# Head-pair and token-unit loops of an attention and feed-forward kernel: unrolled code replaced by loops with a register counter

### What does this kernel compute?

```python
def _attn_ref(q, k, v):                       # (4, 8, 576, 64) each
    q_rot, k_rot = (rotate(q), rotate(k))
    scores = 1.0 / np.sqrt(D) * np.matmul(q_rot, k_rot.transpose(0, 1, 3, 2))
    scores = scores - np.max(scores, axis=-1, keepdims=True)
    attn = np.exp(scores)
    attn = attn / (np.sum(attn, axis=-1, keepdims=True) + 1e-09)
    return np.matmul(attn, v).astype(np.float32)

def _moe_ref(x, w_in, w_out):                 # (2304, 512), (512, 2048), (2048, 512)
    h = x @ w_in
    g = h - np.tanh(h)
    return (g @ w_out).astype(np.float32)

def _moe2_ref(x, w_in, w_out):
    h = x @ w_in
    g = h * (1.0 / (1.0 + np.exp(-1.702 * h)))
    return (g @ w_out).astype(np.float32)

x = attn_out.transpose(0, 2, 1, 3).reshape(B * S, H * D)
x = _moe_ref(x=x, **moe_kwargs)
return _moe2_ref(x=x, **moe2_kwargs)
```

### Which lines change?

On TensorE, ScalarE and VectorE, pairs 1 to 14 become a loop of 7 passes with two pairs in its body, and units 1 to 4 of each layer a loop of 2 passes with two units in its body; the first and the last pair and unit stay outside. SyncE loops over pairs 1 to 12 in 6 passes, GpSimd likewise. Inside the loops, the pair or unit number is an expression of the engine's register `g`, and so are the wait values and DRAM addresses that are derived from it. The order of the steps and the work of each are unchanged. SyncE's unit loop stays a Python loop.

```diff
         def pair_loop(engine, body):
-            for pair in range(PAIRS):
-                body(pair, pair % 2)
+            body(0, 0)
+            with engine.Fori(0, (PAIRS - 2) // 2) as g:
+                body(g * 2 + 1, 1)
+                body(g * 2 + 2, 0)
+            body(PAIRS - 1, (PAIRS - 1) % 2)
...
         def unit_loop(engine, m, body):
-            for u in range(UNITS):
-                body(m, u, u % 2)
+            body(m, 0, 0)
+            with engine.Fori(0, (UNITS - 2) // 2) as g:
+                body(m, g * 2 + 1, 1)
+                body(m, g * 2 + 2, 0)
+            body(m, UNITS - 1, 1)
...
-            for pair in range(PAIRS - 2):
-                body(pair, pair % 2)
+            body(0, 0)
+            with sp.Fori(0, (PAIRS - 4) // 2) as g:
+                body(g * 2 + 1, 1)
+                body(g * 2 + 2, 0)
+            body(PAIRS - 3, 1)
...
-            for pair in range(PAIRS):
+            body(0, 0)
+            with pool.Fori(0, (PAIRS - 4) // 2) as g:
+                body(g * 2 + 1, 1)
+                body(g * 2 + 2, 0)
+            for pair in range(PAIRS - 3, PAIRS):
                 body(pair, pair % 2)
```

### What did one profiled run look like?

The page is one execution under the profiler, slowest core; times in us unless marked ns, Lnnn a source line. Parts: engine busy times, 40 slices in busy tenths (PEclk is TensorE's granted clock), DMA queues, the critical chain, the costliest instruction groups (busy, mean ns, idle before and its releaser), DMA issues.

```text
span 1206.1 us, 17105 instructions
## 1 busy us (share of the span) xinstructions
PE 1141.5 (95%) x6640; PEld 1064.5 (88%) x6640; DVE 603.8 (50%) x1045; ACT 582.7 (48%) x1259; POOL 235.0 (19%) x227
## 2 busy tenths in 40 slices
PE   3889989989988999999999999999999999999998
PEld 3787878878877999999999999999999999999997
DVE  5888888888888563333223332346432232323222
ACT  3888888888888553223223222345322232222222
POOL 7476676666632000000000000000000000000000
PEclk9989999998999999999999999999999999999999
DMA  4223232222341442000000000034200000000000
GB/s 129 64 66 99 60 80 82 77 79 67 92 136 47 127 134 91 27 27 8 19 27 27 27 27 27 27 93 127 69 1 27 27 27 27 27 27 1 27 1 27
DMA packets 58640, 65.72 MB, mean 54 GB/s; under 512 B 9920, under 2 KB 47808, under 8 KB 58560
## 3 DMA queue, kind: packets, MB, share of 16 engines
q1 hardware_dynamic: 58560, 64.63, 17.9%
HBM read 41.03 MB, written 14.16 MB: 46 GB/s over the span
## 4 chain that ended last, share of the span: by engine, by line
PE 79%; ACT 11%; DVE 8%; issue 1%; DMA 1%; SPq 0%; POOL 0%; DVEq 0%; ACTq 0%; POOLq 0%
PE PS L579 33%; PE PS L599 16%; PE PS L596 16%; PE PS L521 4%; PE PS L502 4%; PE PS L534 4%; ACT probs L638 3%; DVE pt_lo L814 2%; ACT pt_hi L647 2%; DVE q_st L824 2%; ACT k_st L658 2%; ACT other_y L669 2%; ACT x_pair L668 2%; DVE neg_max L806 1%; PE PS L487 1%
## 5 line engine op out<-in xcount | busy, mean ns | idle before, releaser
L579 PE MATMUL PS<-x_hi,w_parts 128*128 128x384 f32 x1536 | 422.8, 336 | 0.0
L910 DVE TENSOR_TENSOR g_raw<-PS,act_t 128x384 f32<-128x384 f32 x192 | 107.0, 557 | 393.9 <-ACT act_t L734 202.4
L579 PEld LDWEIGHTS PS<-x_hi,w_parts 128*128 128x128 f32 x1536 | 280.6, 188 | 4.2
L579 PE MATMUL PS<-x_lo,w_parts 128*128 128x384 f32 x768 | 257.2, 335 | 0.0
L596 PE MATMUL PS<-g_hi,w_parts 128*128 128x384 f32 x768 | 210.3, 334 | 0.4 <-DVE x_out L851 0.4
L599 PE MATMUL PS<-w_parts,g_hi 128*128 128x512 f32 x576 | 195.2, 393 | 1.0 <-DVE y_sb L925 0.8
L915 DVE TENSOR_TENSOR g_lo<-g_raw,g_hi 128x384 fp32r<-128x384 f32 x192 | 107.2, 558 | 113.6 <-ACT g_hi L741 113.6
L741 ACT ACTIVATE g_hi<-g_raw 128x384 fp32r<-128x384 f32 x192 | 100.8, 525 | 123.1 <-DVE g_raw L910 121.6
L734 ACT ACTIVATE act_t<-PS 128x384 f32<-128x384 f32 x96 | 47.2, 492 | 212.7 <-PE PS L579 212.7
L579 PEld LDWEIGHTS PS<-x_lo,w_parts 128*128 128x128 f32 x768 | 144.1, 188 | 4.1
L732 ACT ACTIVATE act_t<-PS 128x384 f32<-128x384 f32 x96 | 47.2, 492 | 206.8 <-PE PS L579 206.8
(11 more groups left out here) (76 smaller groups left out, 1302.2 us busy)
## 6 DMA issues: line engine op xcount, KB each, us to landing
k_sw<-k_st SPq DMA_DIRECT2D x32, 288.0 KB, 3.8
x_raw<-x_scratch SPq DMA_DIRECT2D x12, 768.0 KB, 4.5
raw_w<-moe_w_in_dram SPq DMA_DIRECT2D x32, 256.0 KB, 3.0
raw_w<-moe_w_out_dram SPq DMA_DIRECT2D x32, 256.0 KB, 3.4
x_scratch<-x_out SPq DMA_DIRECT2D x16, 288.0 KB, 2.2
x_scratch<-y_sb SPq DMA_DIRECT2D x6, 768.0 KB, 5.4
raw_k<-k_dram SPq DMA_DIRECT2D x16, 256.0 KB, 2.9
raw_q<-q_dram SPq DMA_DIRECT2D x16, 256.0 KB, 3.1
```

The costliest lines, as they stand in the source:

```text
L579: last = nc.tensor.matmul(h_banks[j % 2], w_parts[:, j, w, c * P:(c + 1) * P], x[par][:, c, :], start=(c == 0 and w == 0 and x is x_hi), s ...
L910: nc.vector.tensor_tensor(g_raw[:, j % 2, :], h_banks[j % 2], act_t[:, j % 2, :], ALU.subtract if m == 0 else ALU.mult).then_inc(g_done, 1)
```

### How fast was the old version?

| | |
|---|---|
| time, median of 3 runs | 1207.86 us (1207.85 to 1209.08) |
| time of the profiled execution | 1207.85 us |
| span of the profile | 1206.1 us |
| instructions | 17105 |
| PE busy | 1141.5 us (95%) |
| DVE busy | 603.8 us (50%) |
| ACT busy | 582.7 us (48%) |
| POOL busy | 235.0 us (19%) |
| attention | 0 to about 400 us |
| feed-forward layers | about 400 to 1206 us |

### What was expected?

Attention was taken as bound by PE, ACT and DVE together, the layers by PE. Jumps of 17 us in attention and 1.4 us in the layers plus 2 us arithmetic gave 20 us, from 1207.9 to 1228 us, range 1208 to 1256.

### Faster or slower?

Run time went up by 0.8%.

The kernel with the loops took 1218.07 us (median, 1216.74 to 1219.3) against 1207.86 us (1207.85 to 1209.08): ratio 1.008, 95% interval 1.0063 to 1.0095. It is 10.2 us slower; 20 us slower was forecast.

A forecast was written before the change was run, and what follows sets the result against it.

The forecast's parts named there:

- What bounds the kernel: Attention: PE, ACT and DVE all nearly always busy, any pause reaches the end; feed-forward layers: PE alone, shorter ACT or DVE pauses vanish.
- Little to win from smaller code: Whole kernel: straight-line code costs almost nothing, since "issue" is only 1% of the chain, 12 us at most.
- Jumps back, 6 passes at 2.9 us = 17 us: Attention: one shared pause of the engines per pass, priced like a 32 KB load from issue to landing, 17 us slower.
- way to the other side: Jumps hidden by queued instructions or targets still held, a third of 12 us issue recovered: 1204 us; faster given 0.1.
- Jumps in the layers, 1.4 us: Feed-forward layers: one jump each, 2.9 us less ACT's 2.2 us wait leaves 0.7 us each, 1.4 us slower.
- Register arithmetic, 0.15 us per pair, 2 us in all: Loop counters make wait values and DMA addresses register arithmetic, mostly hidden: 0.15 us per pair over 14 pairs, 2 us slower.
- The clock: Upward risk: the granted clock, 0.95 in attention against 1.00 in the layers, may fall in the jumps' pauses; no separate chance.

### Why the direction was right and the size was not

The kernel with the loops took 1218.07 us against 1207.86 us, 10.2 us more, where 20 were forecast. The main cause is TensorE's granted clock, not the loops' own work. With the loops, the clock fell to its lower level in every pair, 16 times in attention where it had fallen 9 times. When 14 transposes per pair that nobody reads filled TensorE's idle stretch in both kernels, the clock stayed at its full level (0 and 1 falls), and the looped kernel was only 2.4 us slower than the unrolled one (1205.76 against 1203.35 us); on the same chip, unfilled, it was 8.5 us slower (1217.15 against 1208.68 us). So 6.1 of 8.5 us hang on the falls and 2.4 us are the loops themselves. Between the profiled filled executions the looped one was 2.4 us late near the end of attention; past the single fall of the unrolled one it was 1.1 us late, and 0.8 us came on behind the last tile, so without any fall the loops cost about 3 us (an estimate: 2.4 and 0.8).

The same kernel shows the clock's part as well. Four executions of the full change took 1219.1 and 1219.2 us at a mean granted clock of 0.978, and 1215.0 and 1215.2 us at 0.981 and 0.980. Of sixteen of the kernel before on that chip, the three at 0.984 took 1209.8 to 1210.03 us and the eight at 0.987 took 1207.65 to 1208.83 us.

- **What bounds the kernel.** The prediction said that a pause of any engine in attention reaches the end and that in the feed-forward layers short pauses vanish. This was right: the same instruction was 10.47 us late at the start of the layers and 10.45 us late near their end.
- **Little to win from smaller code.** Right: the code fetched was halved, 1.09 to 0.58 MB, and nothing came back; the share of "issue" in the chain went up, from 1% to 4%.
- **Jumps back, 6 passes at 2.9 us = 17 us.** This is the step that failed. No row of the kernel before priced a jump, and the prediction took the 2.9 us of a 32 KB load for each pass, as if the target always had to be loaded anew. With the clock held up, looped pairs took 22.97 us without a jump and 22.98 to 23.04 us in the first five with one, so a jump over a body of two pairs costs 0.01 to 0.07 us. In the trace of the full change, the queue that brings most of the code (q8) moved no block between 97 and 403 us, where before it moved one about every 20 us: the body was held. The price was of the right kind only for a body that no longer fits: with six pairs in the body, TensorE's branch took 4.15 us instead of 0.21 to 0.25, TensorE stood idle for 3.4 us, and the pair was about 7 us longer. The prediction had named the held target as its way to the other side; it should have asked how large the body was.

  The Trainium skill, page "Runtime: NRT & Kernel Launch", section "Instruction fetch mechanics", says that a taken branch to a target outside the current window of two blocks (of 256 instructions) forces a fetch before execution goes on, and that TensorE's instruction memory holds 2048 instructions. The runs agree with the second figure as far as they go: the two-pair body has some 680 instructions of TensorE in the trace and jumps for next to nothing, and the six-pair body, some 2040 by three times that, pays. They don't agree with a window of two blocks for TensorE, which 680 instructions are already past. The page's sizes don't explain everything either: ScalarE (some 480 instructions in six pairs) and VectorE (some 400) paused about 3 us too, under the 512 that it gives for the other engines.
- **Jumps in the layers, 1.4 us.** They cost nothing that the traces show, since the kernel with loops was 10.46 us late at the start of the layers and 10.45 at their last tile. ScalarE waits 2.2 us for TensorE ahead of each tile there (212.7 us in 95 waits before, 211.1 in 94 after), room enough for more than a jump took.
- **Register arithmetic, 0.15 us per pair, 2 us in all.** This was near. At the full clock a looped pair is 0.12 us longer than an unrolled one, 1.3 us over twelve pairs; another 0.9 us arise before the second pair ends, around the entry into the loops, and their cause isn't shown. Most of the arithmetic is hidden, but at four places per pair it stood between a wait on VectorE and the transpose behind it, which then started 0.124 instead of 0.054 us after VectorE's end. With those two waits swapped on TensorE, the kernel was 0.35% over the kernel before instead of 0.7 to 0.8%, partly through four fewer falls.
- **The clock.** The prediction mentioned it as an upward risk, as something that might fall in the pauses of the jumps. It fell without such pauses, behind the idle stretch that the kernel before had already, where TensorE waits for the split of q (0.8 and 1.2 us of idle time in some 3 us). It became the largest term, and the sum had no line for it.

The two errors had opposite signs: 17 us for jumps that cost almost nothing, nothing for falls that cost about 6 to 8 us. The direction was right partly by that luck.

How a loss of 2 to 3 us brings seven more falls isn't shown. The looped pairs, 23.7 to 24.0 us with a fall, lie close to the 23.9 us at which falls follow each other, so once a fall comes behind the idle stretch, the next one does too; in the kernel before, pairs of 22.9 to 23.5 us slid out of step, and some pairs were spared. Measured from GpSimd's widening instruction, the falls before come 16.2, 16.9 and 17.3 us into three pairs in a row, and then two pairs have none; in the full change they come 17.5 to 18.2 us into every pair from the second on, and these pairs, the last left out, take 23.84 us on average. That fits the traces, and also the same code running at 22.97 us in one stretch and 23.6 to 24.0 us in another of one run. But it is a reading only, and its first test failed: two more transposes per pair cost the unrolled kernel nothing (ratio 0.9997) and brought the looped one from 0.8% down to 0.33% over the kernel before, where the theory had wanted more falls in the first (it kept its 9) and no gain in the second. Which costs bring the pairs into step, and which out of it, stays open.

The Trainium skill, page "TensorE: Matmul & The Clock Gate", section "HAM oscillation — how this bites in real kernels", describes a kernel that waits once in each tile and pays the lower clock in every one of them, and advises a loop order that keeps TensorE busy. This kernel agrees with the pattern, one fall per pair. The idle time differs: that kernel waits several us for a transfer, while here two pieces of 0.8 and 1.2 us stood ahead of the falls. And here cheap filling work did in place of a new order.

### What carries over to other kernels?

Price a loop's jump by whether its body still fits into the engine's instruction memory (two pairs did, six did not), and by a load's latency only where it doesn't. Put a wait whose value needs arithmetic ahead of the wait that ends last. When single parts of a change don't add up to the whole, count the falls of the granted clock in each run before looking for a mechanism in the code. Where TensorE has a short idle stretch in every repetition, transposes that nobody reads can be worth more than tuning the stretch away: here they made the unrolled kernel 5.3 us faster (1203.35 against 1208.68 us).

### What did the hardware show that was not expected?

- Adding TensorE work shortened the time: with two repeated transposes per pair the looped kernel took 0.33% instead of 0.8% more than the kernel before.
- With the clock at its full level, twelve pairs in a row of the filled unrolled kernel took 22.85 to 22.88 us each; the same twelve in the unfilled kernel before and the full change spread from 22.86 to 23.98 us.
- A jump back over two pairs kept TensorE's branch instruction 0.21 to 0.25 us, and from 98 to 334 us no code was fetched at all; over six pairs the branch took 4.15 us.
- Where a register instruction stood between the wait and the transpose, the transpose started 0.07 us later (0.124 against 0.054 us after VectorE's end).
